# Attention inputs laid out for long runs in a local-attention kernel with two MLP layers behind it: q head by head, values of two heads side by side, no padding

**Profiler page.** The page is one execution under the profiler, slowest core; times in us unless marked ns, Lnnn a source line. Parts: engine busy times, 40 slices in busy tenths (PEclk is TensorE's granted clock), DMA queues, the critical chain, the costliest instruction groups (busy, mean ns, idle before and its releaser), DMA issues.

```text
span 969.6 us, 16132 instructions
## 1 busy us (share of the span) xinstructions
PE 910.8 (94%) x5936; PEld 859.2 (89%) x5936; DVE 405.1 (42%) x780; ACT 416.7 (43%) x1106; POOL 150.1 (15%) x141
## 2 busy tenths in 40 slices
PE   5676677999999999999999999999999999999998
PEld 4565666999999999999999999999999999999996
DVE  7676675432323323323224244344344343343432
ACT  7667576754434434344346632232232222232222
POOL 4444453750000000000016630000000000000000
PEclk8788798999999999999999999999999999999999
DMA  5546553430000000000014400000000000000000
GB/s 129 148 122 155 135 139 101 141 100 1 1 1 1 0 0 0 0 0 1 1 44 130 124 31 1 1 33 1 1 32 0 33 0 0 32 1 1 33 1 33
DMA packets 71185, 41.42 MB, mean 43 GB/s; under 512 B 41696, under 2 KB 62688, under 8 KB 71136
## 3 DMA queue, kind: packets, MB, share of 16 engines
q1 hardware_dynamic: 71136, 40.78, 15.1%
HBM read 36.05 MB, written 4.72 MB: 42 GB/s over the span
## 4 chain that ended last, share of the span: by engine, by line
PE 84%; SPq 11%; issue 2%; DMA 2%; DVE 1%; ACT 0%; ACTq 0%; DVEq 0%
PE ps_h L503 41%; PE ps_y L524 21%; PE ps_y L522 21%; SPq L256 3%; SPq L240 3%; SPq L250 2%; SPq L251 1%; DMA kpad<-in_kt 1%; DMA wstage<-in_w_in 1%; SPq L242 1%; PE ps_s L411 0%; SPq L252 0%; SPq L255 0%; PE ps_x L455 0%; SPq L262 0%
## 5 line engine op out<-in xcount | busy, mean ns | idle before, releaser
L644 ACT ACTIVATE g_hi<-tmp 128x384 fp32r<-128x384 f32 x192 | 101.0, 526 | 261.9 <-PE ps_y L524 152.2
L503 PE MATMUL ps_h<-xs_hi,win_late_lo 128*128 128x384 f32 x576 | 193.8, 336 | 0.0
L503 PE MATMUL ps_h<-xs_hi,win_late_hi 128*128 128x384 f32 x576 | 193.8, 336 | 0.0
L503 PE MATMUL ps_h<-xs_lo,win_late_hi 128*128 128x384 f32 x576 | 193.6, 336 | 0.0
L793 DVE TENSOR_TENSOR g_lo<-tmp,g_hi 128x384 fp32r<-128x384 f32 x192 | 107.4, 559 | 204.7 <-ACT g_hi L644 204.7
L638 ACT ACTIVATE tmp<-ps_h 128x384 f32<-128x384 f32 x192 | 94.3, 491 | 227.7 <-PE ps_h L503 225.3
L785 DVE SCALAR_TENSOR_TENSOR tmp<-tmp,ps_h 128x384 f32<-128x384 f32 x96 | 53.2, 554 | 161.8 <-ACT tmp L641 161.0
L503 PEld LDWEIGHTS ps_h<-xs_lo,win_late_hi 128*128 128x128 f32 x576 | 108.3, 188 | 3.3
L503 PEld LDWEIGHTS ps_h<-xs_hi,win_late_hi 128*128 128x128 f32 x576 | 108.2, 188 | 3.2
L503 PEld LDWEIGHTS ps_h<-xs_hi,win_late_lo 128*128 128x128 f32 x576 | 108.3, 188 | 0.0
L789 DVE TENSOR_TENSOR tmp<-tmp 128x384 f32<-128x384 f32 x96 | 55.2, 575 | 121.9 <-ACT tmp L638 121.9
(11 more groups left out here) (94 smaller groups left out, 1469.2 us busy)
## 6 DMA issues: line engine op xcount, KB each, us to landing
wstage<-in_w_in SPq DMA_DIRECT2D x32, 256.0 KB, 2.8
wstage<-in_w_out SPq DMA_DIRECT2D x32, 256.0 KB, 2.8
qbd<-in_qt SPq DMA_DIRECT2D x32, 144.0 KB, 3.6
kpad<-in_kt SPq DMA_DIRECT2D x16, 288.0 KB, 3.8
v<-in_v SPq DMA_DIRECT2D x16, 288.0 KB
out<-wstage SPq DMA_DIRECT2D x18, 256.0 KB, 2.2
vwin<-in_v SPq DMA_DIRECT2D x32, 112.0 KB
vwin<-in_v SPq DMA_DIRECT2D x32, 33.5 KB
```

What stands on the lines that cost most here:

```text
L503: mm = pe.matmul(o, w_chunk(0, a, j)[:, c * P:(c + 1) * P], xs[x][:, slot, c, :], start=(c == 0 and p == 0), stop=(c == CH - 1 and p == 2))
L644: act.activation(g[0][:, j % 2, :], x, ACT.Copy).then_inc(hi_ready, 1)
```

**Old kernel.**

| | us |
|---|---|
| median of 3 runs | 970.12 |
| lowest, highest | 968.46, 970.82 |
| span of the profiled execution, first to last instruction | 969.6 |
| median less that span | 0.5 |
| TensorE busy in the span | 910.8 (94%) |
| ScalarE busy | 416.7 (43%) |
| VectorE busy | 405.1 (42%) |
| GpSimd busy | 150.1 (15%) |

**Task.**

```python
q_d = q.reshape(B, H, 144, 4, D).mean(axis=3)      # k_d, v_d the same way
out_d = softmax(scale * q_d @ k_d.T) @ v_d          # pooled attention, 144 x 144
out_up = np.repeat(out_d, 4, axis=2)
mask = np.abs(pos[:, None] - pos[None, :]) < 4      # local attention: 3 keys to each side
out_local = softmax(where(mask, scale * q @ k.T, -1e9)) @ v
x = (out_up + out_local) as (2304, 512)
x = elu(x @ w_in0) @ w_out0                         # d_ff = 2048
x = (s * relu(x @ w_in1) ** 2 + b) @ w_out1
```

**Modification.**

- q lies in the buffer head by head, all 576 positions of a head in one run (`qbd` of shape 128 x 4 x 2 x 576). Its transfers have 64 rows of 2304 bytes instead of 576 runs of 256 bytes.
- On the host the two heads of a pair are put side by side in v, so that a value row of the pair is one run of 512 bytes (2048 in the pooled layout). Per pair `load_v` still has seven transfers: a 64-row and a 6-row one for the seven inner windows, the same two for the first window and for the last window, and the 72-row pooled one.
- The windows of the first and last tile are moved inside the sequence (`WSTART`) instead of reaching into padding. `kpad` becomes `kall` without padding columns, and the mask is built for three groups of tiles, with twelve small selects on GpSimd instead of four and two memsets.
- `vwin`, `probt`, `probdt` and `vd` have only the rows that are used (70 or 72), so the memsets of the other rows go, and with them the waits of SP for them.
- GpSimd waits for the band before its first pooling of q by a semaphore (it had it in order before).
- The matmuls keep their number and their columns; those of the values contract over 70 or 72 rows instead of 128.

```diff
-            qbd = sba("qbd", [P, CH, NT, 2, QT])
-            kpad = sba("kpad", [P, CH, KPAD])
-            vwin = sba("vwin", [P, CH, 2, NT, D])
-            v4 = sba("v4", [KD, CH, 2, 2, POOL * D])
+            qbd = sba("qbd", [P, CH, 2, S])
+            kall = sba("kall", [P, CH, S])
+            vwin = sba("vwin", [WIN, CH, NT, 2, D])
+            v4 = sba("v4", [KD, CH, 2, POOL, 2 * D])
...
             def load_qk(bb, slot):
                 for h in range(2):
                     rows = slice(h * D, (h + 1) * D)
-                    sp.dma_start(qbd[rows, slot, :, h, :],
-                                 q_t[bb, 2 * slot + h].rearrange("d (t x) -> d t x", t=NT)).then_inc(qk_loaded[slot], 16)
-                sp.dma_start(kpad[:, slot, REACH:REACH + S],
+                    sp.dma_start(qbd[rows, slot, h, :], q_t[bb, 2 * slot + h]).then_inc(qk_loaded[slot], 16)
+                sp.dma_start(kall[:, slot, :],
                              k_t[bb, 2 * slot:2 * slot + 2].rearrange("h d s -> (h d) s")).then_inc(qk_loaded[slot], 16)
 
             def load_v(bb, slot):
-                vp = v[bb, 2 * slot:2 * slot + 2]
-                for h in range(2):
-                    inner = vp[h, QT - REACH:QT - REACH + (NT - 2) * QT, :].rearrange("(t r) d -> r t d", r=QT)
-                    tail = vp[h, 2 * QT - REACH:2 * QT - REACH + (NT - 2) * QT, :].rearrange("(t r) d -> r t d", r=QT)
-                    sp.dma_start(vwin[0:QT, slot, h, 1:NT - 1, :], inner).then_inc(v_loaded[slot], 16)
-                    sp.dma_start(vwin[QT:WIN, slot, h, 1:NT - 1, :], tail[0:2 * REACH]).then_inc(v_loaded[slot], 16)
-                sp.dma_start(v4[:, slot].rearrange("p h k x -> p (h k) x"),
-                             vp.rearrange("h (k p i) d -> p (h k) (i d)", k=2, i=POOL)).then_inc(v_loaded[slot], 16)
-                vp = vp.rearrange("h s d -> s h d")
-                sp.dma_start(vwin[REACH:WIN, slot, :, 0, :], vp[0:WIN - REACH]).then_inc(v_loaded[slot], 16)
-                sp.dma_start(vwin[0:WIN - REACH, slot, :, NT - 1, :], vp[S - WIN + REACH:S]).then_inc(v_loaded[slot], 16)
+                vp = v[bb, slot]
+                inner = vp[QT - REACH:QT - REACH + (NT - 2) * QT].rearrange("(t r) x -> r t x", r=QT)
+                rest = vp[2 * QT - REACH:2 * QT - REACH + (NT - 2) * QT].rearrange("(t r) x -> r t x", r=QT)
+                dst = vwin[:, slot].rearrange("p t h d -> p t (h d)")
+                sp.dma_start(dst[0:QT, 1:NT - 1, :], inner).then_inc(v_loaded[slot], 16)
+                sp.dma_start(dst[QT:WIN, 1:NT - 1, :], rest[0:2 * REACH]).then_inc(v_loaded[slot], 16)
+                for t in (0, NT - 1):
+                    a = WSTART[t]
+                    sp.dma_start(dst[0:QT, t, :], vp[a:a + QT]).then_inc(v_loaded[slot], 16)
+                    sp.dma_start(dst[QT:WIN, t, :], vp[a + QT:a + WIN]).then_inc(v_loaded[slot], 16)
+                sp.dma_start(v4[:, slot].rearrange("p k i x -> p k (i x)"),
+                             vp.rearrange("(k p i) x -> p k (i x)", k=2, i=POOL)
+                             ).then_inc(v_loaded[slot], 16)
...
             load_qk(0, 0)
             load_qk(0, 1)
-            sp.wait_ge(pads_zero, 6)
             load_v(0, 0)
             load_qk(0, 2)
-            sp.wait_ge(slots_zero, 3 * (CH - 1))
             load_v(0, 1)
...
             for h in range(2):
-                half = band[h * QT:(h + 1) * QT]
-                then(pool.affine_select(out=half, in_=half, compare_op=ALU.is_ge, fill=MASKED, base=0,
-                                        pattern=[[0, NT], [1, WIN]], channel_multiplier=-1))
-                then(pool.affine_select(out=half, in_=half, compare_op=ALU.is_ge, fill=MASKED, base=2 * REACH,
-                                        pattern=[[0, NT], [-1, WIN]], channel_multiplier=1))
-            then(pool.memset(band[:, 0, 0:REACH], MASKED))
-            pool.memset(band[:, NT - 1, WIN - REACH:WIN], MASKED).then_inc(consts_ready, 1)
+                for a, z in ((0, 1), (1, NT - 1), (NT - 1, NT)):
+                    low = a * QT - WSTART[a] - REACH
+                    part = band[h * QT:(h + 1) * QT, a:z, :]
+                    then(pool.affine_select(out=part, in_=part, compare_op=ALU.is_ge, fill=MASKED, base=-low,
+                                            pattern=[[0, z - a], [1, WIN]], channel_multiplier=-1))
+                    last = pool.affine_select(out=part, in_=part, compare_op=ALU.is_ge, fill=MASKED, base=low + 2 * REACH,
+                                              pattern=[[0, z - a], [-1, WIN]], channel_multiplier=1)
+                    if h == 0 or z < NT:
+                        then(last)
+            last.then_inc(consts_ready, 1)
+            pool.wait_ge(consts_ready, 2)
...
-                act.activation(vwin[QT:P, slot].rearrange("p h t d -> p (h t d)"), ident[QT:P, 0:1].broadcast_to([P - QT, 2 * NT * D]),
-                               ACT.Copy, scale=0.0).then_inc(slots_zero, 1)
...
-            dve.memset(kpad[:, :, 0:REACH], 0.0).then_inc(pads_zero, 1)
-            dve.memset(kpad[:, :, KPAD - REACH:KPAD], 0.0).then_inc(pads_zero, 1)
-            dve.memset(vwin[0:REACH, :, :, 0, :], 0.0).then_inc(pads_zero, 1)
-            dve.memset(vwin[QT:P, 0], 0.0).then_inc(pads_zero, 1)
             dve.memset(stat[:], 1.0).then_inc(dve_order, 1)
-
-            dve.memset(vd[QT:P], 0.0).then_inc(rows_zero, 1)
-            dve.memset(probdt[QT:P], 0.0).then_inc(rows_zero, 1)
-            dve.memset(probt[QT:P], 0.0).then_inc(rows_zero, 1)
```

More of the change, by code:

```diff
@@ L38, in attention_moe_moe2 @@
     WIN = QT + 2 * REACH
-    KPAD = S + 2 * REACH
     NTA = 5
+    WSTART = [min(max(t * QT - REACH, 0), S - WIN) for t in range(NT)]
     NTX = 5
@@ L55, in attention_moe_moe2 @@
     assert TOK % TB == 0 and DM == 512 and PAIRS == J and PAIRS % 4 == 0
+    NV = 7
     G_CREDIT = 2
@@ L99, in attention_moe_moe2 @@
             probd = sba("probd", [2 * QD, 2, NM, SD])
-            probt = sba("probt", [P, NT, P])
-            probdt = sba("probdt", [P, 2, NT, 2, QT // POOL])
+            probt = sba("probt", [WIN, NT, P])
+            probdt = sba("probdt", [KD, 2, 2, SD])
             band = sba("band", [P, NT, WIN])
@@ L127, in attention_moe_moe2 @@
         slots_zero = sem("slots_zero")
-        rows_zero = sem("rows_zero")
         consts_ready = sem("consts_ready")
@@ L357, in pool_v @@
             def pool_v(n, u):
-                pool.wait_ge(v_loaded[u], 112 * (n + 1))
-                x = v4[:, u].rearrange("p h k x -> p (h k) x")
-                pool.tensor_tensor(x[:, :, 0:2 * D], x[:, :, 0:2 * D], x[:, :, 2 * D:4 * D], ALU.add).then_inc(v_part, 1)
+                pool.wait_ge(v_loaded[u], 16 * NV * (n + 1))
+                x = v4[:, u]
+                pool.tensor_tensor(x[:, :, 0:2, :], x[:, :, 0:2, :], x[:, :, 2:4, :], ALU.add).then_inc(v_part, 1)
                 pool.wait_ge(v_part, n * CH + u + 1)
-                pool.tensor_tensor(vd[0:KD, u % 2], x[:, :, 0:D], x[:, :, D:2 * D], ALU.add).then_inc(v_pooled, 1)
+                pool.tensor_tensor(vd[:, u % 2], x[:, :, 0, :], x[:, :, 1, :], ALU.add).then_inc(v_pooled, 1)
             def lo_w(layer, j, half, slot, early=False):
@@ L372, in _ @@
             pool_q(0, 1)
-            pool.wait_ge(rows_zero, 1)
             pool_v(0, 0)
-            pool.wait_ge(slots_zero, 3 * (CH - 1))
+            pool.wait_ge(slots_zero, 2 * (CH - 1))
             def step(n, u, left):
@@ L410, in scores @@
                     for h in range(2):
-                        mm = pe.matmul(ps_s[h * QT:(h + 1) * QT, bank, a:a + WIN], qbd[:, u, t, h, :],
-                                       kpad[:, u, t * QT:t * QT + WIN], start=True, stop=True)
+                        mm = pe.matmul(ps_s[h * QT:(h + 1) * QT, bank, a:a + WIN], qbd[:, u, h, t * QT:(t + 1) * QT],
+                                       kall[:, u, WSTART[t]:WSTART[t] + WIN], start=True, stop=True)
                 mm.then_inc(scores_ready, 1)
@@ L446, in values @@
                 slot = u % 2
-                pe.wait_ge(v_loaded[u], 112 * (n + 1))
+                pe.wait_ge(v_loaded[u], 16 * NV * (n + 1))
                 pe.wait_ge(x_ready, i + 1)
@@ L454, in band_tiles @@
                             o = ps_x[rows, 0, t * QT:(t + 1) * QT] if t < NTA else ps_x[rows, 1, (t - NTA) * QT:(t - NTA + 1) * QT]
-                            mm = pe.matmul(o, vwin[:, u, h, t, :], probt[:, t, h * QT:(h + 1) * QT], start=True, stop=True)
+                            mm = pe.matmul(o, vwin[:, u, t, h, :], probt[:, t, h * QT:(h + 1) * QT], start=True, stop=True)
                     return mm
@@ L467, in values @@
                 band_tiles(range(NTA, NT)).then_inc(values_ready, 1)
-            pe.wait_ge(pads_zero, 4)
+            pe.wait_ge(pads_zero, 2)
             scores(0, 0)
@@ L472, in _ @@
             pe.wait_ge(masked, 1)
-            pe.wait_ge(slots_zero, 3 * (CH - 1))
+            pe.wait_ge(slots_zero, 2 * (CH - 1))
```

(8 more changed lines are left out.)

14 lines of the change are left out of this document (7 added, 7 removed).

**Effect.** New time over old: 0.973, so faster.

The changed kernel takes 942.84 us (median of 4 runs, 940.98 to 946.48) against 969.78 (4 runs, 968.46 to 970.82) for the kernel before beside it: ratio 0.973, 95% interval 0.9705 to 0.9755. The gain is 27 us where 44 were forecast; 942.84 lies just above the range that ended at 941. The profiled execution took 941.55 us with a span of 939.7, and its durations are set against that span.

The account below looks back on a forecast made before the run. Late loads behind a held-up SP queue were taken to bound attention. First step at 17.3, 14 steps of 6.6 (92.4), 5.82 and 4.84 make 120.4 instead of 164.8 us: span 925.2, time 926, forecast 921 to 932, range 921 to 941.

Parts of the forecast that it names:

- The SP queue, held up by the 67-row transfers: Attention loads: undrained transfers hold the queue up for 2.8 of 9.06 us a pair, which should go with the change.
- The issuing: SP queue after the change: its own issuing takes 6.25 to 7.25 us a pair, 6.65 taken.
- the edge issues: SP queue: four edge-window transfers a pair take together 1.7 to 2.7 us with their gaps, 2.1 taken.
- The selects: Set-up on GpSimd: twelve band selects, 0.63 us for 490 columns and 0.24 for 70, 6.2 us in all from 2.35.
- 14 steps of 6.6: Attention loop: 14 steps at 6.6 us each, set by ScalarE and VectorE, 92.4 us; they took 9.84 each before.
- How fast the engines go when the loads are there is shown by the steps between the stalls: Attention loop before: steps without stalls of 6.38 to 6.69 us, so about 6.6 us a pair is the floor.
- with runs of 512 bytes and more I cost them at nothing: DMA engines: 199 GB/s needed on the mean, 223 seen in a stretch of short runs, so no cost.
- rival 2: Attention loads stay late: at 160 GB/s a pair needs 8.2 us, 22 us more in all, 948 us; chance 0.10.
- the clock does not decide here: TensorE in the attention loop: 5.6 to 6.1 us a step, whether its granted clock is 0.62 or 1.00 of 2.4 GHz.
- The first step: Start of the attention loop: begins at 17.3 us, 16.4 plus 0.9 for the later mask.
- pooled q later too: Set-up: GpSimd turns to q at 8.5 us, not 6.2; part of the upper bound of +2 us.
- The fifteenth step: End of the attention loop: without exponentials of later pairs, 5.82 us as before.

Follow-up runs that it names:

- e3: Kernel before, with each of the two 67-row edge transfers of v cut into one of 64 and one of 3 rows; 952.06 us, ratio 0.9811.
- e6: Changed kernel with GpSimd's poolings of q and v cut to a few columns, loads whole (computes something else); 940.46 us, ratio 0.9679.
- e7: Changed kernel with one wait added: GpSimd pools q only after VectorE has normalised the pair, nothing left out; 938.32 us, ratio 0.9668.
- e1: Changed kernel with the loop's q, k and v loads cut to 16 columns a row, same issues and waits; 944.71 us, ratio 0.975.
- e11: Changed kernel with the small loads of e1 and the added wait of e7, GpSimd's work whole; 933.63 us, ratio 0.9608.
- e10: Changed kernel with both cuts, the small loads of e1 and the light GpSimd pooling of e6; 932.20 us, ratio 0.961.
- e14: Kernel of e10 with the first weight chunk of a batch issued one loop step earlier by SP; 926.73 us, ratio 0.9574.
- e8: Changed kernel with one short 76-column mask built by GpSimd and copied to the nine tiles by VectorE; 942.02 us, ratio 0.9707.
- e9: Changed kernel with the 4608-byte window rows of e5, the wait of e7 and the short band of e8; 934.44 us, ratio 0.9615.
- e5: Changed kernel with the value windows laid out on the host, one transfer of 70 rows of 4608 bytes replacing six; 947.34 us, ratio 0.9737.
- e12: Changed kernel with the light GpSimd pooling of e6 and the 4608-byte window rows of e5; 933.04 us, ratio 0.964.
- e13: Kernel of e9 with the first weight chunk of a batch issued one step of the SP queue earlier; 938.47 us, ratio 0.9684.

**Why the prediction came out wrong in size.**

**Right.** The SP queue, held up by the 67-row transfers, set the pace: e3 gives 18 of the 27 us. The MLP stage kept its 804.8 us. The issuing came out at 6.33 us a pair without weight loads (6.65 forecast with the hold-up gone and the chunks in), and the edge issues at 2.47, in their bounds. The selects took 0.63 and 0.24 us as the line through two rows had given, and the first mask began at 9.14 (9.35 forecast).

**The step that failed is the term "14 steps of 6.6".** They took 7.45 (19.46 to 123.73 is 104.27 us), 11.9 us more than 92.4 and most of the 14.5 by which the span missed 925.2. Three sentences carried that term, and each failed in its own way.

- *"How fast the engines go when the loads are there is shown by the steps between the stalls"*. In the earlier trace rows the loads were there for the step's scores, but GpSimd had waited for v, and all 16 normalising products ran in 0.81 or 0.82 us. The clean steps showed the engines without most of a clash that the late loads themselves prevented. With loads on time VectorE needs 519 ns an instruction in the middle stretch (85.09 / 164), without GpSimd's reading 426 (e6), before 450 (57.99 / 129). From the first step to the end of the fifteenth VectorE is busy for 103.8 us, and for 86.7 in e6; of the 17 us the three tiny operations are 12 and the normalising product 5. e6 and e7 show this part.
- *"with runs of 512 bytes and more I cost them at nothing"*. The DMA engines were taken to give 223 GB/s, seen over 6 us, and to be asked for 199 (203 with the bytes counted right). They gave 183 at a share of 1.01, by which a pair takes 7.3 us. That is rival 2, which took 160 GB/s and 948 us with a chance of 0.10. But it was not what set these steps: with the bytes gone they did not fall (e1). The loads count once GpSimd is held back (e7 against e11); how much of that is bytes and how much one late weight chunk, the runs do not part.
- *"the clock does not decide here"*. The rows at a clock of 0.62 held 64 matmul instructions and those at full clock 104, so the equal busy times hid a difference: the same 36 score matmuls ran in 1.33 us a step after a clean one and in 1.96 to 2.37 in the steps that a pause had opened. The 36 that the rows of 64 lack are these score matmuls. With the full work in every step, pauses of 1.13 to 3.27 us left four of the 14 steps with TensorE busy for all but 0.08 us of them, at clocks of 0.70 to 0.85. e10 and e14 show the price of such a stall together with the late chunk that caused it, not of the clock by itself.

Shown, then, is that GpSimd's reading lengthens VectorE's operations (e6) and that the kernel is faster when it is held back (e7). That taking it away alone gave so little (2.4 to 5 us) points to a second bound close behind it, and that this lies in the loads is argued from the waits of e6, from e7 against e11 and from e14. All removed together, the time is 16.1 us less. That kernel, 926.73 us, is the forecast's number, reached with steps of 6.69: the sum was right for a kernel whose loads and GpSimd cost nothing.

**The first step**, forecast at 17.3, began at 19.46. The estimate followed the mask; it had named "pooled q later too" for its upper bound and did not take it. TensorE's queue shows that this was the path:

```profile
10.40 1.75 PE L422 MATMUL ps_sd<-kd,qd 128*96 128x144 f32 x6 [2.14 <-POOL qd L358]
12.09 1.20 PE L413 MATMUL ps_s<-kall,qbd 128*64 128x70 f32 x16
```

The pooled scores of pair 0 waited for q, pooled at 8.46 behind the band, and the scores of pair 1 stand behind them. It cost 2.2 us in the sum but, as e8 shows, nothing clear of the noise in the time. The fifteenth step (6.10 for 5.82) and the way to the MLP stage (5.07 for 4.84) add the last half microsecond; and the median lies 3.1 us above the profiled span, 0.5 were allowed.

**Left open.** How the 0.3 us a step of e9 over e14 divides between GpSimd's reading, loads at 196 GB/s and clock; each kernel's step is from one execution. e6 with the earlier chunk, which would part the chunk from the bytes, was not run. Why TensorE entered the MLP stage at 1.2 GHz in four kernels is not known. Whether the 72-row pooled transfer is slow for its row count was not tried.

**What to carry to other kernels.**

A step that looks clean between two stalls shows the engines in the company that the stalls gave them: before its length is taken as the new pace, ask which engine was held off by the late data, and lay its operations over the others' as they will fall when the data is there. Count the bytes of the new pace against the DMA rate in a long busy stretch, not in the best six microseconds. When two bounds are close, test them together as well as one by one, and compare them step by step as well as by the whole time. Where one engine's reading holds up another, a single wait that puts the flexible one's work behind the critical operation can be worth more than making the loads faster (here 4.5 us against none). Look for the clash in the smallest operations too: they lost more than the large one.

**What the runs showed of the hardware that was not expected.**

- VectorE, blocked by GpSimd, seems to have been passed over when GpSimd went on to its next queued operation (76.20 and 77.42, L715 having started at 75.75). Even a TENSOR_SCALAR of nine columns went from 0.16 to 1.25 us beside GpSimd's L370 (106.27).
- Over 90 us the DMA engines showed a busy share of 1.00 to 1.01 at 183 to 189 GB/s with rows of 512 to 2304 bytes (after, e6); with the windows in rows of 4608 they moved 185 to 196 at 0.87 to 0.94 (e5, e9, e12, e13).
- Of two transfers of 67 rows in a row the first was issued in 0.26 to 0.31 us and the second in 2.12 to 4.02, at all 16 pairs; as 64 + 3 rows, 0.62 and 0.33 each.
- The transposes behind a pause of 3.27 us took 1.79 us for eight where 1.04 is usual, and the step that they open ran at a clock of 0.82. A pause of 1.13 us was followed by a step at 0.70.
